# A slot table in DRAM, scattered to by each token, in place of small matmuls that name each pass's rows

**Profiler page.** One profiled execution on the slowest core, in us unless ns is written; L12 is line 12 of the kernel. 1 busy time (PEld: TensorE's weight loads), 2 busy tenths in 40 slices (PEclk: granted clock), 3 DMA queues, 4 the chain that ended last, 5 costly groups with the idle time before them and its releaser, 6 DMA issues.

```text
span 1151.3 us, 19464 instructions
## 1 busy us (share of the span) xinstructions
PE 1128.4 (98%) x7001; PEld 1003.3 (87%) x7001; DVE 745.7 (65%) x1342; ACT 447.4 (39%) x945; POOL 352.8 (31%) x383
## 2 busy tenths in 40 slices
PE   8889999999999999999999999999999999999997
PEld 5678998899999899999999899899989888898885
DVE  5776456776866876776777687452168655666563
ACT  4882134333433433443443443331143433434332
POOL 3332465542433333243333335200000322222221
PEclk9999999999999999999999999999999999999999
DMA  7715001411311321231131120260003656665653
GB/s 181 192 41 173 8 6 50 128 37 56 110 55 34 95 74 38 74 93 55 58 107 38 55 74 19 73 229 20 28 19 133 181 158 188 186 181 142 175 152 66
DMA packets 120554, 108.87 MB, mean 95 GB/s; under 512 B 23664, under 2 KB 95344, under 8 KB 120480
## 3 DMA queue, kind: packets, MB, share of 16 engines
q1 hardware_dynamic: 113624, 93.53, 26.6%
q0 software_dynamic: 5680, 14.06, 5.8%
q10 hardware_dynamic: 1176, 0.30, 0.1%
HBM read 96.95 MB, written 10.91 MB: 94 GB/s over the span
## 4 chain that ended last, share of the span: by engine, by line
PE 91%; DVE 3%; ACT 2%; issue 1%; DMA 1%; POOL 1%; SPq 0%; POOLq 0%; DVEq 0%; ACTq 0%
PE bank L1806 8%; PE bank L1807 8%; PE bank L1808 8%; PE bank L1760 8%; PE bank L1762 7%; PE bank L1764 7%; PE bank L1633 7%; PE bank L1635 7%; PE bank L1634 7%; PE bank L1619 6%; PE bank L1621 6%; PE bank L1620 6%; ACT prs L788 1%; PE bank L1891 1%; PE bank L1919 1%
## 5 line engine op out<-in xcount | busy, mean ns | idle before, releaser
L1806 PE MATMUL bank<-w2hi,hS 128*128 128x512 f32 x432 | 168.5, 390 | 0.0
L1807 PE MATMUL bank<-w2lo,hS 128*128 128x512 f32 x432 | 168.4, 390 | 0.0
L1808 PE MATMUL bank<-w2hi,hS 128*128 128x512 f32 x432 | 168.1, 389 | 0.0
L636 POOL TENSOR_TENSOR s<-u,s 128x256 f32<-128x256 f32 (+1 forms) x48 | 38.7, 806 | 328.8 <-DVE u L1290 328.8
L1633 PE MATMUL bank<-w2hi,hhi 128*128 128x512 f32 (+1 forms) x336 | 132.9, 396 | 0.0
L1635 PE MATMUL bank<-w2hi,hlo 128*128 128x512 f32 (+1 forms) x336 | 131.4, 391 | 0.0
L1634 PE MATMUL bank<-w2lo,hhi 128*128 128x512 f32 (+1 forms) x336 | 131.3, 391 | 0.0
L1760 PE MATMUL bank<-xhi,wop 128*128 128x320 f32 (+1 forms) x384 | 115.0, 300 | 1.9 <-ACT s L898 1.2
L1762 PE MATMUL bank<-xlo,wop 128*128 128x320 f32 (+1 forms) x384 | 113.5, 296 | 0.0
L1764 PE MATMUL bank<-xhi,wop 128*128 128x320 f32 (+1 forms) x384 | 113.4, 295 | 0.0
L1069 DVE SCALAR_TENSOR_TENSOR hlo<-bank,hhi 128x336 fp32r<-128x336 f32 (+1 forms) x112 | 58.5, 523 | 70.1 <-ACT hhi L929 41.4
(11 more groups left out here) (267 smaller groups left out, 2727.6 us busy)
## 6 DMA issues: line engine op xcount, KB each, us to landing
w1p<-in_moe_w_dram SPq DMA_DIRECT2D x96, 256.0 KB, 3.4
w1raw<-in_moe_w_dram SPq DMA_DIRECT2D x44, 512.0 KB, 5.4
w2raw<-in_moe_w_dram SPq DMA_DIRECT2D x44, 512.0 KB, 4.9
w2p<-in_moe_w_dram SPq DMA_DIRECT2D x48, 256.0 KB, 2.9
qkraw<-in_q_dram SPq DMA_DIRECT2D x16, 144.0 KB
out_dram<-ysb POOLq DMA_DIRECT2D x3, 768.0 KB, 10.4
x1rows<-acc SPq DMA_DIRECT2D x9, 256.0 KB, 2.0
qkraw<-in_k_dram SPq DMA_DIRECT2D x14, 144.0 KB
```

The costliest lines, as they stand in the source:

```text
L1806: pe.matmul(y[:, :], hh, w2hi[:, f, :], start=(p == 0 and fi == 0), stop=False)
L1807: pe.matmul(y[:, :], hh, w2lo[:, f, :], start=False, stop=False)
L1808: ins = pe.matmul(y[:, :], hl, w2hi[:, f, :], start=False, stop=(p == POS - 1 and fi == 1))
```

**Timings so far.**

- device time, median of 3: 1157.89 us (1154.61 to 1158.62)
- profiled execution: its time, its span: 1153.03 us, 1151.3 us
- PE busy: 1128.4 us (98%), 7001 matmuls
- DVE busy: 745.7 us (65%)
- ACT busy: 447.4 us (39%)
- POOL busy: 352.8 us (31%)
- chain that ended last, by engine: PE 91%, DVE 3%, ACT 2%, issue 1%, DMA 1%, POOL 1%
- matmuls of the rounds (L1884): 243, 166 ns each (median), 876.9 to 1116.1 us
- granted TensorE clock, mean: 0.998

**Reference program.**

```python
N, D, E, F = 1152, 512, 8, 1024          # tokens, width, experts, hidden width
logits = x @ w_gate
noise_scale = np.log1p(np.exp(x @ w_noise))
noisy_logits = logits + noise_scale * noise
top2 = np.argpartition(-noisy_logits, 2, axis=1)[:, :2]
top2_l = np.take_along_axis(noisy_logits, top2, axis=1)
top2_l = top2_l - top2_l.max(-1, keepdims=True)
top2_w = np.exp(top2_l)
top2_w /= top2_w.sum(-1, keepdims=True) + 1e-09
out = np.zeros((N, D), dtype=np.float32)
for e in range(E):
    for k in range(2):
        mask = top2[:, k] == e
        if not mask.any():
            continue
        h = np.maximum(x[mask] @ w1[e], 0.0)
        out[mask] += top2_w[mask, k, None] * (h @ w2[e])
```

**Modification.** Every token computes, for each of its two experts, the address of its slot: expert, chunk of 336 slots and place in the chunk. It scatters an entry of three numbers (row to read, row to add to, weight) there, in a table `slots` in DRAM whose free slots were filled beforehand with spare rows and weight 0. That makes 18 indirect DMAs of 128 entries of 12 bytes on GpSimd, 12 for the first six token tiles and 6 for the last three. When all have landed, the table is read back to SBUF (`slot_table`) in one DMA; each pass then copies its block of the table. The rounds of 27 matmuls, their one-hots and the weight parts are left out. VectorE waits for the table (`slots_in`) after the last hidden block of pass 0, ahead of the split of the next w1.

```diff
@@ -288,9 +286,9 @@
         x1rows = nc.dram_tensor("x1rows", [N, D], F32, kind="Internal").ap()
+        slots = nc.dram_tensor("slots", [P * PER_ROW, 3], F32, kind="Internal").ap()
...
@@ -665,16 +660,18 @@
             pool.wait_ge(l1_done, PLAIN * G * FC)
             pool.iota(iotaS[:, :], pattern=[[1, GS]], base=0, channel_multiplier=0,
                       allow_small_or_imprecise_dtypes=True).then_inc(iota_ready, 1)
-            pool.iota(told[:, :, 0:1], pattern=[[P, TILES], [0, 1]], base=0, channel_multiplier=0,
-                      allow_small_or_imprecise_dtypes=True).then_inc(iota_ready, 1)
-            pool.iota(told[:, :, 1:2], pattern=[[0, TILES], [0, 1]], base=0, channel_multiplier=1,
-                      allow_small_or_imprecise_dtypes=True).then_inc(iota_ready, 1)
-            pool.memset(told[:, :, 2:3], 1.0).then_inc(iota_ready, 1)
             pool.iota(iota8[:, :, :], pattern=[[0, TILES], [1, E]], base=0, channel_multiplier=0,
                       allow_small_or_imprecise_dtypes=True).then_inc(iota_ready, 1)
             pool.iota(iota16[:, :, :], pattern=[[1, NP_], [0, E]], base=0, channel_multiplier=0,
                       allow_small_or_imprecise_dtypes=True).then_inc(iota_ready, 1)
             pool.memset(hotb[:, ROUTED[0][1]:, :], 0.0).then_inc(iota_ready, 1)
+            pool.iota(entry[:, :, :, 0:2], pattern=[[P, TILES], [0, TOP], [0, 2]], base=0, channel_multiplier=1,
+                      allow_small_or_imprecise_dtypes=True).then_inc(iota_ready, 1)
+            link(pool.memset(slot_table[:, :, :, :], 0.0))
+            link(pool.iota(slot_table[:, :, :, 1:2], pattern=[[0, BLOCKS2], [P, TT], [0, 1]], base=N,
+                           channel_multiplier=1, allow_small_or_imprecise_dtypes=True))
+            pool.dma_start(slots.rearrange("(p x) m -> p (x m)", p=P),
+                           slot_table[:, :, :, :].rearrange("p b t m -> p (b t m)")).then_inc(slots_blank, 16)
             pool.wait_ge(x1_stored, 16 * 2 * TT)
             for i in range(TILES - 2 * TT):
                 pool.wait_ge(x1_late[i], 16)
...
@@ -688,12 +685,24 @@
                         in_offset=bass.IndirectOffsetOnAxis(ap=rnext[0:r, tt:tt + 1], axis=0)
                         ).then_inc(xs_in[tt], 16)
 
+            pool.wait_ge(slots_blank, 16)
+            for m, (i0, i1) in enumerate(ROUTED):
+                pool.wait_ge(entry_ready, m + 1)
+                for i in range(i0, i1):
+                    for kk in range(TOP):
+                        pool.indirect_dma_start(
+                            out=slots, out_offset=bass.IndirectOffsetOnAxis(ap=address[:, kk, i:i + 1], axis=0),
+                            in_=entry[:, i, kk, :], in_offset=None).then_inc(slots_filled, 16)
+            pool.wait_ge(slots_filled, 16 * TOP * TILES)
+            pool.dma_start(slot_table[:, :, :, :].rearrange("p b t m -> p (b t m)"),
+                           slots.rearrange("(p x) m -> p (x m)", p=P)).then_inc(slots_in, 16)
+
             pool.wait_ge(tab_ready, 1)
             passes = pool.value_load(tab[0:1, NP_:NP_ + 1], min_val=E, max_val=MAXPASS)
             with pool.Fori(0, passes) as p:
                 pool.wait_ge(xs_transposed, p + 1)
                 pool.sem_inc(pool_relay, 1)
-                pool.wait_ge(rows_ready, p + 2)
+                pool.wait_ge(rows_ready, p + 1)
                 pool.sem_inc(pool_relay, 1)
                 gather()
 
...
@@ -859,6 +868,12 @@
                 i0, i1 = ROUTED[n]
                 act.wait_ge(noise_exps, exps_before)
                 act.activation(tL[:, i0:i1, :], tE[:, i0:i1, :], ACT.Ln, bias=1.0).then_inc(softplus_ready, 1)
+
+            def top_exp(n):
+
+                i0, i1 = ROUTED[n]
+                act.wait_ge(top_ready, n + 1)
+                act.activation(wtop[:, 1, i0:i1], wtop[:, 0, i0:i1], ACT.Exp).then_inc(dexp_ready, 1)
 
             def x_sum_hi(k, b):
 
...
@@ -1208,11 +1223,35 @@
                     dve.tensor_scalar(onehotR[:, i, :], iotaS[:, :], place[:, i, 0:1], None, ALU.is_equal
                                       ).then_inc(onehotR_ready, 1)
 
-            def first_onehots(i0, i1):
-                for i in range(i0, i1):
-                    ins = dve.tensor_scalar(onehot[:, i, :], iotaS[:, :], place[:, i, 0:1], None, ALU.is_equal)
-                if i1 == TILES:
-                    ins.then_inc(onehot_ready, 1)
+            def place_in_chunk(i0, i1):
+
+                rk, ch, wi = (t[:, :, i0:i1] for t in (nth, chunk, within))
+                link(dve.tensor_tensor(ranked[:, :, i0:i1, :], hot[:, :, i0:i1, :], spread(rank[:, i0:i1, :], 1, TOP),
+                                       ALU.mult))
+                link(dve.tensor_reduce(rk, ranked[:, :, i0:i1, :], AX.X, ALU.add))
+                link(dve.tensor_scalar(ch, rk, GS - 1.0, None, ALU.is_gt))
+                for m in range(2, CHUNKS):
+                    link(dve.scalar_tensor_tensor(ch, rk, m * GS - 1.0, ch, ALU.is_gt, ALU.add))
+                link(dve.scalar_tensor_tensor(wi, ch, -float(GS), rk, ALU.mult, ALU.add))
+
+            def entries(n, i0, i1):
+
+                ch, wi, tn, af = (t[:, :, i0:i1] for t in (chunk, within, tile_no, at_f))
+                link(dve.tensor_scalar(tn, wi, P - 1.0, None, ALU.is_gt))
+                for m in range(2, TT):
+                    link(dve.scalar_tensor_tensor(tn, wi, m * P - 1.0, tn, ALU.is_gt, ALU.add))
+                link(dve.tensor_copy(af, i8[:, i0:i1, 0:TOP].rearrange("p i k -> p k i")))
+                link(dve.scalar_tensor_tensor(af, af, float(CHUNKS * TT), tn, ALU.mult, ALU.add))
+                link(dve.scalar_tensor_tensor(af, ch, float(TT), af, ALU.mult, ALU.add))
+                link(dve.scalar_tensor_tensor(af, tn, -float(P * PER_ROW), af, ALU.mult, ALU.add))
+                link(dve.scalar_tensor_tensor(af, wi, float(PER_ROW), af, ALU.mult, ALU.add))
+                link(dve.tensor_copy(address[:, :, i0:i1], af))
+                dve.wait_ge(dexp_ready, n + 1)
+                link(dve.tensor_scalar(wtop[:, 2, i0:i1], wtop[:, 1, i0:i1], 1.0, EPS, ALU.add, ALU.add))
+                link(dve.reciprocal(wtop[:, 3, i0:i1], wtop[:, 2, i0:i1]))
+                link(dve.tensor_copy(entry[:, i0:i1, 0, 2], wtop[:, 3, i0:i1]))
+                dve.tensor_tensor(entry[:, i0:i1, 1, 2], wtop[:, 1, i0:i1], wtop[:, 3, i0:i1], ALU.mult
+                                  ).then_inc(entry_ready, 1)
 
             def x1_low(i):
 
...
@@ -1382,44 +1422,21 @@
 
 
             link(dve.memset(sums[:, :, :], 0.0))
-            first_onehots(*ROUTED[0])
+            entries(0, *ROUTED[0])
             x1_low(TILES - 1)
             choose(1, *ROUTED[1])
-
-            dve.tensor_tensor(wtop[:, 0, :], m8[:, :, 1], m8[:, :, 0], ALU.subtract).then_inc(top_ready, 1)
             find_first_slots(1, *ROUTED[1])
-            first_onehots(*ROUTED[1])
-
-            def read_rows(links):
-
-                links(dve.tensor_reduce(rowf[:, :], got[:, :, 0:2], AX.X, ALU.add))
-                dve.tensor_copy(rnext[:, :], rowf[:, :]).then_inc(rows_ready, 1)
-
-            def other_rows(links):
-
-                links(dve.tensor_tensor(hasf[:, :], got[:, :, 2], spare[:, 1, :], ALU.mult))
-                links(dve.tensor_tensor(hasf[:, :], hasf[:, :], spare[:, 0, :], ALU.add))
-                links(dve.tensor_tensor(onext[:, :], rowf[:, :], hasf[:, :], ALU.add))
-
-            dve.wait_ge(dexp_ready, 1)
-            link(dve.tensor_scalar(wtop[:, 2, :], wtop[:, 1, :], 1.0, EPS, ALU.add, ALU.add))
-            link(dve.reciprocal(wtop[:, 2, :], wtop[:, 2, :]))
-            link(dve.tensor_tensor(wtop[:, 3, :], wtop[:, 1, :], wtop[:, 2, :], ALU.mult))
-            for kk in range(TOP):
-                link(dve.tensor_tensor(wall[:, kk, :, :], hot[:, kk, :, :], spread(wtop[:, 2 + kk, :], 2, E), ALU.mult))
-            link(dve.tensor_tensor(wall[:, 0, :, :], wall[:, 0, :, :], wall[:, 1, :, :], ALU.add))
-            for m in range(3):
-                link(dve.tensor_copy(wparts[:, :, m, :], wall[:, 0, :, :]))
-                if m < 2:
-                    link(dve.tensor_tensor(wall[:, 0, :, :], wall[:, 0, :, :], wparts[:, :, m, :], ALU.subtract))
-            dve.tensor_copy(told[:, :, 3:NM], wparts[:, :, :, 0]).then_inc(told_ready, 1)
+            place_in_chunk(*ROUTED[1])
+            dve.tensor_copy(total[:, :], rank[:, TILES, :]).then_inc(total_copied, 1)
+            entries(1, *ROUTED[1])
 
             for c in range(DC):
                 dve.wait_ge(x2hi_ready, c + 1)
                 dve.tensor_tensor(x2lo[:, c, :], psX2[c][:, 0:GS], x2hi[:, c, :].bitcast(F32), ALU.subtract
                                   ).then_inc(x2lo_ready, 1)
 
-            counts = rank[:, TILES, :]
+            dve.wait_ge(total_copied, 1)
+            counts = total[:, :]
             link(dve.tensor_scalar(npass[:, :], counts, float(GS), 1.0, ALU.is_gt, ALU.add))
             for m in range(2, -(-N // GS)):
```

(119 more changed lines are left out.)

**Effect.** Run time stayed within half a per cent, up by 0.35%.

The changed kernel takes 1158.89 us (median of 22 runs, 1155.94 to 1162.55), the kernel before 1154.59 us in the same comparison (22 runs, 1152.94 to 1158.62). The ratio is 1.0035 (95% interval 1.0027 to 1.0042): the change costs about 4 us, a small but clear loss.

The account below looks back on a forecast made before the run. The prediction took the second mixture to be bound by TensorE: 7.3 us off for the rounds, about 8 us on for one stall, summed as +0.6 us, giving 1158.5 us, no change, with a range of 1151 to 1168.

Parts of the forecast that it names:

- A round costs TensorE 0.79 us, 0.95 for a first one; 7.3 us in all: Second mixture, TensorE: nine rounds of 27 small matmuls (243) leave its path, saving about 7.3 us.
- VectorE's one-hots cost nothing: Second mixture, VectorE: the one-hots and exact weight parts leave it without changing the time, because it has slack.
- The scatters run from 866 to 893 us, the table is back at 900.5, the gathers are issued by 906: Pass 0, GpSimd: 18 scatters 1.5 us apart, landing and read back 3 to 4 us each, then relay and three gathers.
- The gathered rows land 3 us after their issue: Pass 0: gathers issued by 906 us land by 909, where TensorE wants the rows at 901.
- slow rival (1167 us): Pass 0: scatters cost 1.9 us each and land late among weight loads, stall 16 us; 0.25 for slower overall.
- A stall of 8 us, and one microsecond of lower clock: Pass 0, TensorE: stands still about 8 us, once, and may come back at the lower clock for a microsecond.

**Why the prediction was right, and where its terms were off.**

The forecast was a gain of 7.3 us for nine rounds of small matmuls, against a single stall of about 8 us in pass 0, with a sum near zero and a total of 1158.5 us. The measured median is 1158.89 us, and the change is a loss of 4.3 us (ratio 1.0035, interval 1.0027 to 1.0042), within the 0.5% called likeliest. That the total came within 0.4 us is luck: it stood on a median of three for the kernel before, 1157.89 us, where 22 executions give 1154.59. This start, 3.3 us too high, made up for a change that was forecast 3.7 us too small (+0.6 against +4.3). The outcome has one main cause: **in pass 0 the rows for the next pass now wait for a table that is filled by 18 scatters, and TensorE loses 12.0 us there, once, against 8.4 us that the missing matmuls give back.** With one round of small matmuls put back for just these rows, so that their gathers no longer wait for the table, the kernel took 1147.9 us. That is 11.0 us less than the changed kernel, where 12.0 less the 0.9 of the round gives 11.1.

Point by point:

- *A round costs TensorE 0.79 us, 0.95 for a first one; 7.3 us in all.* Right, and a little low. A pass became 33.35 - 32.45 = 0.90 us shorter, and leaving seven rounds out of the kernel before saved 6.7 us. With the 2.1 us won ahead of pass 0's transposes the gain is 2.1 + 6.3 = 8.4 us.
- *VectorE's one-hots cost nothing.* Right: with them left out as well, that kernel took 1148.42 us, as with them (1148.43).
- *The scatters run from 866 to 893 us, the table is back at 900.5, the gathers are issued by 906.* The times were near: 868.5 to 892.5, 899.9 and 906.5 us, in a profile whose second mixture starts 1.8 us late, so 1.8 us less on the clock of the profile before. The parts behind them were off, and made up for one another: the 18 scatters took 24.0 us of GpSimd, 1.34 each in place of 1.5, the landing of the last took 4.9 us in place of 3 to 4, and the read back 2.5 in place of 3 to 4. Nor was the mechanism complete. Four more scatters added 2 us, not 5, because the landing stood behind 4 MB of weight loads until 897 us; with 2 MB of those held back, the wait was 1.4 us and four more scatters cost 5 us in the profiles, 7 between the medians.
- *The gathered rows land 3 us after their issue.* Here the sum went wrong. The last gather was issued by 906.5 us and used from 913.0 us on, 6.5 us later. The kernel before had already shown more than 3: its median of 5.6 us leaves over 4 behind an issue of about 1.2. What came on top are the loads of the next w1, which VectorE's wait for the table had put off: they start at 902.4 us and share the DMA engines with the gathers. Held back, the gathers landed in 3.5 us, issue included, where they took 7.3, and the kernel took 1153.95 us, the time of the kernel before. With the w2 loads held too it took 1150.2 us, less than the kernel before. Landing late among the weight loads stood in the prediction only for the scatters, as part of its slow rival (1167 us). Moving VectorE's work ahead of its wait alone changed nothing (1158.27 us), since the same loads then met the table's read.
- *A stall of 8 us, and one microsecond of lower clock, which the sum left out.* The third tile of layer 2 started 9.8 us late. TensorE was idle for 8.0 us of them, as many as forecast; the rest passed in transposes of single tiles, between waits and at the lower clock. Twelve matmuls then ran at 0.43 us each in place of 0.23, another 2.2 us. With 36 idle matmuls in the gap the granted clock stayed at 1.00 and the kernel took 1156.8 us, 2 us less, though the rows came no sooner.
- The sum is then 12.0 - 8.4 = +3.7 us (from unrounded terms), where +0.6 was forecast; both misses are of size, not of direction. The end of the kernel adds 1.2 us: from the last transposes to the end it took 14.6 to 14.8 us in the three profiles without the table, and 15.3 to 16.3 in the nine with it. The last add lands 4.0 us after its issue in both, so these come behind it; what they are isn't settled.

**What to carry to other kernels.**

A structure that is cheaper in every later pass can still lose by its first use: work out when the first consumer wants it, and serve that one consumer by the old, costlier way. A series of small DMAs has two ends, the engine that issues them and the transfers they meet, and shortening one only uncovers the other; look at which bulk loads your own waits release. A wait on a slower path also shifts the loads behind it, so place or hold the bulk loads that aren't urgent around the small transfers that are.

**What was unexpected of the hardware.**

- The same gathers of 128 and 80 rows of 2 KB landed after 3.5 us without weight loads beside them and after 7.3 us among 2 MB of weight loads (medians of three, issue included); the read of the 144 KB table took 2.4 us, or 5.9 to 7.3 with such loads in front. The loads come from SyncE's queue and the gathers from GpSimd's. The Trainium skill, DMA: Bandwidth & Descriptors, section "Issuing engines are not separate DMA queues", says that DMAs started by ScalarE, SyncE or GpSimd run on the same 16 DMA engines and interleave. These numbers agree.
- Scatters of 128 entries of 12 bytes landed in 2.2 us (median of 18, issue included), where gathers of 2 KB rows without loads beside them took 3.4 to 3.5. Their number was the cost: 0.95 to 1.47 us each on GpSimd, and 0.30 between two. The six issued among the weight loads took 5.8 us (median), up to 6.3.
- A pause of TensorE from 902.8 us, broken only by short sets of transposes, brought the granted clock to 0.58 of full speed from 903 to 914 us, and to 0.50 from 906.5 to 918.5; from 918.6 us on it was 1.00 again. The matmuls of 512 columns that followed took 0.43 us each, which is 512 columns at 1.2 GHz, and then 0.23, near 2.4 GHz. The Trainium skill, TensorE: Matmul & The Clock Gate, "Part 1: The HAM clock gate", section "What's actually happening", knows just these two levels, and the trace agrees.
